# Low query halves computed on VectorE from the raw query, GpSimd's token sums moved, and head 14's shift cut in two

### What does this kernel compute?

```python
def _attn_ref(q, k, v, proj):
    q_bits = (np.einsum('bhsd,dk->bhsk', q, proj) > 0).astype(np.int64)
    k_bits = (np.einsum('bhsd,dk->bhsk', k, proj) > 0).astype(np.int64)
    powers = 2 ** np.arange(n_bits)
    q_bucket = np.sum(q_bits * powers, axis=-1)
    k_bucket = np.sum(k_bits * powers, axis=-1)
    mask = q_bucket[:, :, :, None] == k_bucket[:, :, None, :]
    scores = scale * np.matmul(q, k.transpose(0, 1, 3, 2))
    scores = np.where(mask, scores, -1000000000.0)
    scores = scores - np.max(scores, axis=-1, keepdims=True)
    attn = np.exp(scores)
    attn = attn / (np.sum(attn, axis=-1, keepdims=True) + 1e-09)
    return np.matmul(attn, v).astype(np.float32)
...
def _moe_ref(x, w_in, w_out):
    h = x @ w_in
    g = h - np.tanh(h)
    return (g @ w_out).astype(np.float32)
...
def _moe2_ref(x, domain_probs, w1, w2):
    p = domain_probs / (domain_probs.sum(-1, keepdims=True) + 1e-09)
    for e in range(E):
        h = np.maximum(x @ w1[e], 0.0)
        out += p[:, e:e + 1] * (h @ w2[e])
```

### What was edited?

- GpSimd no longer scales the query in place for heads 2 to 15 (`q_scale`); its rounding multiplies by the scale. For these heads the low half of the query (64 x 768) is made on VectorE with one instruction, after the clamp of the head's last tile.
- In the third tile's step of every head, VectorE takes the low half of the second bank ahead of the clamp, and not behind it.
- GpSimd's token sums (`x_sum`, `x_rest`) are made two steps later, in a few cases three.
- The shift of head 14's output is two transfers and two additions of 384 columns each. The copy of keys beside the queries is issued ahead of the shift, and one load of down weights half a pair later.

```diff
@@ -196,6 +196,7 @@
         o_full = sem("o_full")
         o_moved = sem("o_moved")
         pv_shifted = [sem(f"pv_shifted{b}") for b in range(2)]
+        last_shifted = [sem("last_shifted0"), sem("last_shifted1")]
         pv_summed = sem("pv_summed")
         eps_added, inverted = sem("eps_added"), sem("inverted")
         inv_turn_full, inv_turn_taken = sem("inv_turn_full"), sem("inv_turn_taken")
@@ -416,9 +417,16 @@
                     if b == 0:
                         wait(sp, x_ready, pr)
                     mine, other = slice(b * D, b * D + D), slice(D - b * D, P - b * D)
-                    if not (isinstance(h, int) and h == HEADS - 2):
-                        sp.dma_start(x_f32[mine, :], pv[b][mine, :]).then_inc(pv_shifted[b], 16)
+                    sp.dma_start(x_f32[mine, :], pv[b][mine, :]).then_inc(pv_shifted[b], 16)
                     sp.dma_start(pv_other[mine, :], pv[b][other, :]).then_inc(pv_shifted[b], 16)
+
+                def shift_last(n):
+
+                    h = HEADS - 2
+                    sp.wait_ge(o_moved, 2 * h + 1 + n)
+                    if n == 0:
+                        sp.wait_ge(pv_summed, PAIRS - 1)
+                    sp.dma_start(pv_other[0:D, tokens(n)], pv[0][D:P, tokens(n)]).then_inc(last_shifted[n], 16)
 
                 def load_v(h):
                     wait(sp, v_lo_ready, h)
@@ -465,16 +473,20 @@
                             load_v(h + 1)
                         if not at_zero(h) and not is_last(h):
                             spread_inverse(h - 1, 1 - b, it)
-                        if not at_zero(h):
-                            shift_part(h - 1, 1 - b, it if b == 1 else it - 1)
                         if exists(h + 2):
                             spread_beside(h + 2, b)
+                        if not at_zero(h):
+                            if is_last(h):
+                                shift_last(0)
+                                shift_last(1)
+                            else:
+                                shift_part(h - 1, 1 - b, it if b == 1 else it - 1)
                         if exists(h + 3):
                             load_q(h + 3)
                         if isinstance(it, int) and it == PAIRS - 2 and b == 1:
                             load_up(sp, w_in[:, 0:G])
+                        if isinstance(it, int) and it == PAIRS - 1 and b == 0:
                             load_down(sp, w_out[0:G, :])
-                        if isinstance(it, int) and it == PAIRS - 1 and b == 0:
                             sp.wait_ge(wu_lo_ready, 1)
                             load_up(sp, w_in[:, G:2 * G])
 
@@ -541,27 +553,26 @@
                                    base=0, pattern=[[-1, P]],
                                    channel_multiplier=1).then_inc(const_ready, 1)
 
-                def q_scale(h):
-
+                def q_scale_first():
+
+                    pool.wait_ge(q_loaded, 32)
+                    pool.wait_ge(q_hi_ready, 2)
+                    raw = q_raw_of(1)
+                    pool.tensor_scalar(raw[:], raw[:], QSCALE, 1.0, ALU.mult, ALU.mult).then_inc(q_scaled, 1)
+
+                def q_round(h, b):
                     pool.wait_ge(q_loaded, 32 * h)
-                    if isinstance(h, int) and h == 1:
-                        pool.wait_ge(q_hi_ready, h + 1)
-                    raw = q_raw_of(h)
-                    pool.tensor_scalar(raw[:], raw[:], QSCALE, 1.0, ALU.mult, ALU.mult).then_inc(q_scaled, 1)
-
-                def q_round(h, b):
-                    pool.wait_ge(q_scaled, h)
                     pool.wait_ge(score_full, QT * (h - 1))
-                    pool.tensor_scalar(q_hi[b][:], q_raw[:], 1.0, 1.0, ALU.mult,
+                    pool.tensor_scalar(q_hi[b][:], q_raw[:], QSCALE, 1.0, ALU.mult,
                                        ALU.mult).then_inc(q_hi_ready, 1)
 
-                def q_rest(h, b):
-                    if isinstance(h, int) and h == 1:
-                        pool.wait_ge(q_lo_ready, h)
-                    pool.wait_ge(q_scaled, h)
-                    pool.wait_ge(q_hi_ready, h + 1)
-                    pool.wait_ge(k_hi_ready, h + 1)
-                    pool.tensor_tensor(q_lo[b][0:D, :], q_raw_of(h)[0:D, :], q_hi[b][0:D, :].bitcast(F32),
+                def q_rest_first():
+
+                    pool.wait_ge(q_lo_ready, 1)
+                    pool.wait_ge(q_scaled, 1)
+                    pool.wait_ge(q_hi_ready, 2)
+                    pool.wait_ge(k_hi_ready, 2)
+                    pool.tensor_tensor(q_lo[1][0:D, :], q_raw_of(1)[0:D, :], q_hi[1][0:D, :].bitcast(F32),
                                        ALU.subtract).then_inc(q_lo_ready, 1)
 
                 def k_round(h, b):
@@ -574,7 +585,8 @@
                     if isinstance(h, int) and h == 1:
                         pool.wait_ge(k_lo_ready, h)
                     pool.wait_ge(k_hi_ready, h + 1)
-                    pool.wait_ge(q_lo_ready, h + 1)
+                    if h == 1:
+                        pool.wait_ge(q_lo_ready, h + 1)
                     pool.tensor_tensor(k_st[b][D:P, :], k_raw_of(h)[D:P, :], k_st[b][D:P, :].bitcast(F32),
                                        ALU.subtract).then_inc(k_lo_ready, 1)
                     pool.wait_ge(k_lo_ready, h + 1)
@@ -605,9 +617,11 @@
                 def x_add_last():
 
                     pool.wait_ge(eps_added, HEADS)
-                    pool.wait_ge(pv_shifted[0], 32 * PAIRS - 16)
-                    pool.tensor_tensor(x_f32[0:D, :], pv[0][0:D, :], pv_other[0:D, :],
-                                       ALU.add).then_inc(pv_summed, 1)
+                    for n in range(2):
+                        pool.wait_ge(last_shifted[n], 16)
+                        add = pool.tensor_tensor(x_f32[0:D, tokens(n)], pv[0][0:D, tokens(n)],
+                                                 pv_other[0:D, tokens(n)], ALU.add)
+                    add.then_inc(pv_summed, 1)
                     pool.wait_ge(pv_summed, PAIRS)
 
                 def x_scale(pr):
@@ -708,25 +722,21 @@
                             if last and b == 1:
                                 x_round_last()
                                 x_add(it - 1)
-                        if qt == 3 and not last:
-                            q_scale(h + 2)
                         if qt == 4 and not last:
                             q_round(h + 2, b)
                             k_round(h + 2, b)
                         if qt == 5 and not last:
-                            q_rest(h + 2, b)
                             k_rest(h + 2, b)
                         if later and t == 8:
                             x_scale(it - 1)
-                        if isinstance(it, int) and it == KT and t == 9:
+                        if it == KT and t == 11:
                             x_sum(0, 3)
-                        if isinstance(it, int) and it == KT + 1:
-                            if t in (1, 2, 3):
-                                x_sum(0, {1: 4, 2: 6, 3: 5}[t])
-                            if t == 9:
-                                x_rest(0, 0)
-                        if isinstance(it, int) and it == KT + 2 and t in (1, 3, 9):
-                            x_rest(0, {1: 1, 3: 2, 9: 3}[t])
+                        if it == KT + 1 and t in (1, 2, 5):
+                            x_sum(0, {1: 4, 2: 6, 5: 5}[t])
+                        if it == KT + 1 and t == 11:
+                            x_rest(0, 0)
+                        if it == KT + 2 and t in (1, 3, 11):
+                            x_rest(0, {1: 1, 3: 2, 11: 3}[t])
                         if last:
                             if t in (2, 8):
                                 x_rest(0, 4 if t == 2 else 5)
@@ -739,8 +749,8 @@
                                 up_sums(1)
 
                 pool.wait_ge(const_ready, 3)
-                q_scale(1)
-                q_rest(1, 1)
+                q_scale_first()
+                q_rest_first()
                 k_rest(1, 1)
                 for it in range(PAIRS):
                     pair(it, last=it == PAIRS - 1)
@@ -1166,6 +1176,12 @@
                 dve.tensor_tensor(projq_hl[D:P, qs], proj_f32[D:P, qs],
                                   projq_hl[D:P, qs].bitcast(F32), ALU.subtract).then_inc(proj_ready, 1)
 
+                def q_rest(h, b):
+                    dve.wait_ge(q_hi_ready, h + 1)
+                    dve.scalar_tensor_tensor(out=q_lo[b][0:D, :], in0=q_raw[0:D, :], scalar=QSCALE,
+                                             in1=q_hi[b][0:D, :].bitcast(F32), op0=ALU.mult,
+                                             op1=ALU.subtract).then_inc(q_lo_ready, 1)
+
                 def clamp(i, t, slot):
 
 
@@ -1253,10 +1269,14 @@
                     for t in range(TILES):
                         i, h, b, qt, first = place(it, t)
                         more = not (last and b == 1)
+                        if not first and qt == 2:
```

(27 more changed lines are left out.)

### What does the profiler show before the change?

One profiled execution on the slowest core, in us unless ns is written; L12 is line 12 of the kernel. 1 busy time (PEld: TensorE's weight loads), 2 busy tenths in 40 slices (PEclk: granted clock), 3 DMA queues, 4 the chain that ended last, 5 costly groups with the idle time before them and its releaser, 6 DMA issues.

```text
span 979.1 us, 16198 instructions
## 1 busy us (share of the span) xinstructions
PE 972.3 (99%) x5407; PEld 906.1 (93%) x5407; DVE 672.8 (69%) x1128; ACT 460.5 (47%) x851; POOL 430.8 (44%) x373
## 2 busy tenths in 40 slices
PE   8999999999999999999999999999999999999998
PEld 6999999999999999999989898998989889898997
DVE  8998898898946565475985656565565655656555
ACT  7888888897444343445543223223332232322321
POOL 5567779897474553744543313133131330413100
PEclk9999999999999999999999999999999999999999
DMA  6676766652001020010110101101002010010002
GB/s 155 167 180 178 183 167 168 179 154 69 22 22 65 1 64 22 22 45 20 39 49 22 44 22 44 43 21 43 21 22 64 21 43 21 21 65 21 22 21 109
DMA packets 50843, 65.12 MB, mean 67 GB/s; under 512 B 5360, under 2 KB 32672, under 8 KB 50800
## 3 DMA queue, kind: packets, MB, share of 16 engines
q1 hardware_dynamic: 50512, 64.29, 23.2%
q10 hardware_dynamic: 240, 0.20, 0.1%
q0 software_dynamic: 48, 0.10, 0.0%
HBM read 43.87 MB, written 3.19 MB: 48 GB/s over the span
## 4 chain that ended last, share of the span: by engine, by line
PE 97%; DVE 1%; DMA 1%; ACT 0%; issue 0%; ACTq 0%; SPq 0%; DVEq 0%
PE ps L1708 36%; PE ps L1731 27%; PE ps L1739 14%; PE ps L1657 7%; PE ps L1627 6%; PE ps L1638 6%; PE ps L1589 2%; DMA q_lo<-k_st 1%; DVE pT_lo L1180 0%; DVE prob L1173 0%; PE ps L1598 0%; PE ps L1834 0%; ACT L821 0%; DVE k_hi L1283 0%; ACTq L251 0%
## 5 line engine op out<-in xcount | busy, mean ns | idle before, releaser
L1708 PE MATMUL ps<-xq_hi,wu_hi 128*128 128x384 f32 x672 | 225.8, 336 | 0.0
L1708 PE MATMUL ps<-xq_lo,wu_hi 128*128 128x384 f32 x672 | 225.7, 336 | 0.0
L1708 PE MATMUL ps<-xq_hi,wu_lo 128*128 128x384 f32 x672 | 225.4, 335 | 0.0
L1392 DVE SCALAR_TENSOR_TENSOR acc<-ps,p_norm,acc 128x512 f32<-128x512 f32 x179 | 134.1, 749 | 98.6 <-PE ps L1731 98.1
L688 POOL TENSOR_TENSOR wu_lo<-wu_raw,wu_hi 128x768 fp32r<-128x768 f32 (+1 forms) x46 | 100.6, 2208 | 219.0 <-ACT wu_hi L894 219.0
L1731 PE MATMUL ps<-wd_hi,g_hi 128*128 128x512 f32 x382 | 150.1, 393 | 0.0
L1731 PE MATMUL ps<-wd_lo,g_hi 128*128 128x512 f32 x382 | 150.0, 393 | 0.0
L1731 PE MATMUL ps<-wd_hi,g_lo 128*128 128x512 f32 x382 | 149.0, 390 | 0.0
L1708 PEld LDWEIGHTS ps<-xq_hi,wu_lo 128*128 128x128 f32 x672 | 126.3, 188 | 4.3 <-DVE hb L1350 0.6
L1708 PEld LDWEIGHTS ps<-xq_lo,wu_hi 128*128 128x128 f32 x672 | 126.2, 188 | 4.2
L1708 PEld LDWEIGHTS ps<-xq_hi,wu_hi 128*128 128x128 f32 x672 | 126.3, 188 | 0.0
(11 more groups left out here) (135 smaller groups left out, 1743.4 us busy)
## 6 DMA issues: line engine op xcount, KB each, us to landing
wu_raw<-in_w SPq DMA_DIRECT2D x64, 128.0 KB, 2.6
wd_raw<-in_w SPq DMA_DIRECT2D x16, 512.0 KB, 3.4
q_raw<-in_qT SPq DMA_DIRECT2D x28, 192.0 KB, 3.5
k_raw<-in_kT SPq DMA_DIRECT2D x28, 192.0 KB, 3.4
wu_raw<-in_w_in SPq DMA_DIRECT2D x32, 128.0 KB, 2.4
wd_raw<-in_w_out SPq DMA_DIRECT2D x8, 512.0 KB, 3.6
v_raw<-in_vP SPq DMA_DIRECT2D x16, 192.0 KB, 2.8
inv_rows<-inv_dram SPq DMA_DIRECT2D x16, 192.0 KB, 3.2
```

Of the source, the lines that this page charges most:

```text
L1392: dve.scalar_tensor_tensor(out=part_of, in0=source, scalar=scale, in1=part_of, op0=ALU.mult, op1=ALU.add).then_inc(down_taken, 1)
L1708: mm = pe.matmul(to, w[:, wslot, k, :], x[:, xslot, k, :], start=start and k + m == 0, stop=k == 1 and m == 2, skip_group_check=not start)
```

### How fast was the old version?

| | |
|---|---|
| median of three runs | 982.08 us (980.37 to 983.11) |
| the profiled execution, and its span | 980.96 us, 979.1 us |
| TensorE matmul, busy | 972.3 us (99%), granted clock 1.00 |
| VectorE, ScalarE, GpSimd, busy | 672.8, 460.5, 430.8 us |
| the same three from 160 to 200 us | 35.31, 34.41, 36.81 of 40 us |
| TensorE from 160 to 200 us | 39.53 of 40 us |
| the chain that ended last | 97% on TensorE |

### What happened to the run time?

New time over old: 1.0077, so slower.

The changed kernel takes 988.88 us (988.3 to 989.11), the kernel before in the same comparison 980.98 us: a ratio of 1.0077, 95% interval 1.0067 to 1.0087. It is 7.9 us slower. The spans of the two profiled executions are 987.2 and 979.1 us.

A forecast was written before the change was run, and what follows sets the result against it. TensorE was taken to bound attention. Plus 1.4 us of bank waits, less 0.5 us of earlier banks, less 0.5 us of GpSimd waits gave plus 0.4 us, no change: 982.3 us predicted, between 979.8 and 986.0.

The forecast's parts named there:

- the price of the moved work: Query's low half on VectorE: 0.95 us estimated for the whole width, from 0.55 us for the half-width form.
- GpSimd's relief: 0.84 us scaling and 1.84 us subtraction per head leave GpSimd; 0.5 us less waiting on and around its chain.
- VectorE's load: The query's subtraction adds 13.3 us over fourteen heads; 0.48 us falls in idle time, 0.47 us delays two low halves.
- The 0.1 us that TensorE was to wait in each of fourteen heads: Fifth transpose of a group waits for its bank behind VectorE's delayed low half; plus 1.4 us in all.
- The strongest way to slower: Delay doesn't die out at the hash bits, holds exponents and banks back 0.3 us every head: 986 us; slower 0.18.
- That VectorE's idle time takes the work: VectorE idles 9.0 us before hash bits and 6.5 us before low halves, 1.2 us a head: work fits, barely.
- The second bank's low half ahead of the clamp: Serves the third tile's transposes, 0.85 us instead of 0.82: gain some 0.03 us a head, 0.5 us in all.
- the halved shift: Head 14's shift ends before a stretch in which TensorE had no gap; should be worth nothing.

### Why was the prediction wrong?

The forecast was no change, 982.3 us, with 986.0 us as the upper end; the changed kernel takes 988.88 us against 980.98.

**The main cause.** The change puts the subtraction for the query's low half on VectorE with both inputs in SBUF, and takes away the wait that kept GpSimd's subtraction for the key's low half behind it. The two then start within a third of a microsecond of each other in every head, level in every second one up to head 8, and whichever starts second does nearly all of its work when the first is through: it ends 0.82 us after the first where it is VectorE's, 1.7 us after where it is GpSimd's. In heads 10 to 13 GpSimd's starts 0.02 to 0.09 us ahead; VectorE's then takes 2.56 to 2.64 us instead of 0.95, the low halves of the next banks come as much later, and TensorE's transposes stand for 1.53 to 1.60 us, 6.2 us in all. With GpSimd's subtraction made to wait for VectorE's, and nothing else altered, the kernel took 982.15 us, 6.7 us less.

**The step that failed** is the price of the moved work: "I estimate 0.95 us for the whole width". The number was right for ten of the fourteen (0.94 to 1.04 us) and wrong for four, because a duration read from a stretch in which GpSimd was idle was used where GpSimd starts an instruction that reads SBUF too. The forecast treated GpSimd's relief and VectorE's load as two separate terms, and had no term for the two meeting. The 0.1 us that TensorE was to wait in each of fourteen heads (1.4 us) do not show either: head 0 has one such wait, of 0.52 us, heads 1 to 9 have none, and heads 10 to 13 have 1.53 to 1.60 us each. (The forecast's terms add up to plus 0.4 us on 982.08, which is 982.5 us and not 982.3; that changes nothing here.) The diff showed the one line that mattered: the key's subtraction no longer waits for the query's.

**The strongest way to slower** was named as a delay of 0.3 us in every head that does not die out. That would be some 4 us whether or not the subtractions meet. With their order fixed by the wait and all of the added work on VectorE, the kernel took 982.15 us, 1.0012 times the kernel before (1.0002 to 1.0021), so most of the delay does die out. The real path was four heads with about 1.55 us each.

**That VectorE's idle time takes the work** held: from 40 to 225 us its idle time before the hash bits fell from 9.0 to 3.3 us and that before the low halves from 6.5 to 0.8 us. In the four kernels in which none of VectorE's subtractions was long they are 3.6 to 4.3 us and 1.0 to 1.7 us, and these kernels took 980.63 to 982.81 us with all of the added work in.

**The second bank's low half ahead of the clamp** was priced at 0.5 us of gain. No run shows that gain, and in the whole kernel it cost time. With it put back behind the clamp the kernel took 980.63 us, as fast as before (ratio 0.9995, 0.9985 to 1.0004), and 1.5 us less than with it ahead and the order of the subtractions fixed by the wait. With the bank behind the clamp VectorE starts its subtraction about 0.2 us ahead of GpSimd's in heads 1 to 13; with it ahead, VectorE is level in every second head. That low half now comes before the clamp, and the clamp, the exponent and the high half that VectorE waits for come later; that this is how the start is lost is argued from the order of the program. So the bank's place made the late start possible. Of the 1.5 us, 0.6 us lie from head 10 to head 13 (41.30 against 40.69 us) and 0.5 us in a wait of TensorE at the end of attention. The 0.6 us are not the bank's place alone: with it ahead, no wait, and ScalarE's token roundings cut, the same stretch took 40.66 us. How the heads are lengthened without a gap that TensorE's rows show stays open.

**Why only the last four heads**: ScalarE's token roundings (0.83 us each) are done there, and put off VectorE's start: in head 10 by 0.02 us, from level with GpSimd's to behind it, and in head 11 by 0.32 us. With these roundings cut to 64 of 768 columns (and the rest filled with zeros by GpSimd in earlier heads), the kernel took 981.48 us and no subtraction of VectorE was long.

**GpSimd's relief and the halved shift** were priced at 0.5 us of gain together with small waits, and at nothing. With the query's work back on GpSimd, and the moved token sums and the halved shift kept, the kernel took 982.23 us (1.0011, 1.0001 to 1.0021), which has the second bank's cost in it. No gain from them shows; they weren't run one by one. Beside the 6.2 us of the four waits, three smaller ones are new or longer in the changed kernel. One of 0.52 us in head 0 stands in every kernel that has the subtraction on VectorE (0.5 to 0.6 us where head 0's subtraction is short, 2.2 us with four small fills ahead of it, where it is long), and not where it is on GpSimd. One of 0.5 us at the end of attention goes with the second bank's place. And the first two waits for the key's low half took 1.4 us against 0.6, ahead of anything that the change touches; these came to anything from nothing to 1.2 us in the later runs.

The rule of the Trainium skill that bears on this is in SBUF — State Buffer, section "Who interferes with whom": two SBUF inputs on VectorE contend with a GpSimd instruction that reads SBUF, for ports that are an exclusive lock, and issue order decides who blocks. The measurements agree, in both directions: 1.84 us became 2.66 on GpSimd, 0.95 became 2.64 on VectorE.

### What carries over to other kernels?

Before moving work between VectorE and GpSimd, list what the other engine starts within its own duration of the new place, and whether VectorE's instruction has two inputs in SBUF while GpSimd's reads SBUF; the later of the two paid nearly the rest of the earlier one's length here, and which was later hung on 0.02 us. Fix the order with a wait, so that the engine with slack is the one that stands (here it was worth 6.7 us), and don't take such a wait away because the data no longer need it. A start 0.2 us ahead did as well here (980.63 us without the wait), but a shift of 0.08 us elsewhere was enough to turn a level start. In a trace this shows as a duration, not as idle time: compare min and max of one line's instructions, not the mean.

### What was not expected of the hardware?

The outcome turns on 0.02 us: at 129.66 us both start and VectorE is done in 0.95 us; at 156.85 and 156.87 us GpSimd is first and VectorE needs 2.64 us. The two outcomes also cost differently: GpSimd second takes 0.6 to 0.8 us longer, VectorE second 1.6 to 1.7 us longer. Four small fills on VectorE that put its subtraction off by 0.07 to 0.08 us a head made the kernel 8.6 us slower (988.88 to 997.44, with nine long subtractions in place of four), while with the order fixed the ratio to the kernel before was 1.0012 with and without them. The four fills are listed with 68 ns each, 0.27 us together, and moved the next instruction by 0.08 us at most.
